# Attention steps of three tiles, with one run of three key tiles of values in each

**Trace summary.** How to read it: one execution, slowest core, us unless ns; L and a number is a source line. 1 busy time by engine, 2 the same in 40 slices (tenths; PEclk the granted TensorE clock), 3 DMA queues, 4 the chain that set the end, 5 groups by cost and what they waited for, 6 DMA issues and landing times.

```text
span 754.7 us, 10926 instructions
## 1 busy us (share of the span) xinstructions
PE 746.6 (99%) x3724; PEld 582.0 (77%) x3724; DVE 481.5 (64%) x897; ACT 433.7 (57%) x785; POOL 179.1 (24%) x176
## 2 busy tenths in 40 slices
PE   8999999999999999999999999999999999999997
PEld 4676666667667888888888888888888888888886
DVE  7977878878767888898889998832223222232223
ACT  6877678677667888776667998842221212121211
POOL 3544454555422444000000444420000000000000
PEclk9999999999999999999999999999999999999999
DMA  7564545543201333000000333310001000010001
GB/s 191 123 155 122 138 104 132 142 108 69 74 1 49 92 99 97 1 0 0 0 0 0 85 106 90 110 31 0 1 1 41 15 0 0 0 56 0 1 1 56
DMA packets 35002, 43.22 MB, mean 57 GB/s; under 512 B 4160, under 2 KB 23312, under 8 KB 34960
## 3 DMA queue, kind: packets, MB, share of 16 engines
q1 hardware_dynamic: 34640, 42.15, 20.5%
q10 hardware_dynamic: 320, 0.53, 0.3%
HBM read 26.61 MB, written 3.15 MB: 39 GB/s over the span
## 4 chain that ended last, share of the span: by engine, by line
PE 96%; DVE 3%; issue 0%; ACT 0%; DVEq 0%
PE y_ps L1029 35%; PE h_ps L954 12%; PE h_ps L956 12%; PE h_ps L955 12%; PE o_ps L934 9%; PE t_ps L916 8%; PE s_ps L906 4%; PE s_ps L902 4%; DVE probs L676 2%; PE p_ps L878 1%; PE o_ps L975 1%; PE p_ps L934 1%; DVE x_lo L697 1%; ACT probs L462 0%; DVE pt_first L691 0%
## 5 line engine op out<-in xcount | busy, mean ns | idle before, releaser
L783 DVE SCALAR_TENSOR_TENSOR t_abs<-t_abs,h_ps 128x512 f32<-128x512 f32 x48 | 33.0, 688 | 187.3 <-ACT t_abs L544 187.3
L954 PE MATMUL h_ps<-x_hi,slot 128*128 (+1 forms) x384 | 149.8, 390 | 0.0
L955 PE MATMUL h_ps<-x_lo,slot 128*128 (+1 forms) x384 | 149.4, 389 | 0.0
L956 PE MATMUL h_ps<-x_hi,slot 128*128 (+1 forms) x384 | 149.4, 389 | 0.0
L544 ACT ACTIVATE t_abs<-h_ps,three_col 128x512 f32<-128x512 f32 x48 | 33.1, 689 | 192.3 <-PE h_ps L956 192.1
L424 POOL TENSOR_TENSOR slot<-w_raw,slot 128x512 fp32r<-128x512 f32 x64 | 81.7, 1295 | 207.8 <-ACT slot L488 207.8
L1029 PE MATMUL y_ps<-g_hi,slot 128*128 128x512 f32 x384 | 126.1, 389 | 0.0
L417 POOL TENSOR_SCALAR probs<-probs,row_inv 128x768 f32<-128x768 f32 x96 | 94.2, 983 | 107.1 <-DVE row_inv L681 107.1
L1029 PE MATMUL y_ps<-slot,g_hi 128*128 128x512 f32 x384 | 118.2, 389 | 0.0
L676 DVE TENSOR_SCALAR_CACHE_REDUCE probs<-s_ps 128x768 f32<-128x768 f32 x96 | 91.7, 956 | 21.5 <-PE t_ps L916 18.7
L462 ACT ACTIVATE probs<-probs,least 128x768 f32<-128x768 f32 x96 | 89.5, 932 | 4.1 <-DVE probs L676 3.3
(11 more groups left out here) (85 smaller groups left out, 1103.9 us busy)
## 6 DMA issues: line engine op xcount, KB each, us to landing
w_raw<-in_moe_w_in SPq DMA_DIRECT2D x32, 256.0 KB, 2.7
w_raw<-in_moe_w_out SPq DMA_DIRECT2D x32, 256.0 KB, 2.7
raw<-in_q SPq DMA_DIRECT2D x16, 192.0 KB, 3.2
v_nat<-in_v SPq DMA_DIRECT2D x16, 192.0 KB, 3.5
raw<-in_k SPq DMA_DIRECT2D x15, 192.0 KB, 3.8
k_main<-q_main SPq DMA_DIRECT2D x15, 192.0 KB, 2.6
k_cross<-q_main SPq DMA_DIRECT2D x15, 192.0 KB, 3.0
k_cross<-q_cross SPq DMA_DIRECT2D x15, 192.0 KB, 2.5
```

Of the source, the lines that this page charges most:

```text
L954: mm(h_ps[b][:, :], w_hi, x_hi[:, kt, cols], start=(kt == 0), stop=False)
L955: mm(h_ps[b][:, :], w_hi, x_lo[:, kt, cols], start=False, stop=False)
L956: last = mm(h_ps[b][:, :], w_lo, x_hi[:, kt, cols], start=False, stop=(kt == KT - 1))
```

**Old kernel.**

| | before |
|---|---|
| time, median of 3 runs | 756.57 us |
| span of the profiled execution | 754.7 us |
| the profiled execution's own time | not given apart; the runs took 756.29 to 756.58 us |
| TensorE busy | 746.6 us (99%) |
| VectorE, ScalarE, GpSimd busy | 481.5, 433.7, 179.1 us |
| granted TensorE clock | 1.00 in each stretch read |
| clamp of one tile (L676), mean | 956 ns |
| transposes' wait for GpSimd, 100 to 200 us | 4.3 us in 7 waits |
| values' wait for x_lo, 100 to 200 us | 1.3 us in 4 waits |

**Computes.**

```python
q_bits = (einsum('bhsd,dk->bhsk', q, proj) > 0);  k_bits = (einsum('bhsd,dk->bhsk', k, proj) > 0)
mask = q_bucket[:, :, :, None] == k_bucket[:, :, None, :]      # buckets made of the bits
scores = where(mask, q @ k.T / sqrt(D), -1e9);  attn = softmax(scores)
x = attn @ v                                     # (1536 tokens, 512)
h = x @ w_in0;   x = rational(h) @ w_out0        # d_ff = 2048
h = x @ w_in1;   out = (h * clip(h + 3, 0, 6) / 6) @ w_out1
```

**Change tried.** From the second pair on a half is two steps of three tiles instead of three steps of two. On TensorE a step is now scores, scores, transposes of n-3, three key tiles of values, transposes of n-2, scores, transposes of n-1. `project` stands behind the first transposes, in front of the values. On the other engines the third tile's work is added, and `split_hi`, `split_lo`, `upper_x`, `lower_x`, `threshold` and the early weights' split get new places.

```diff
 # TensorE
-            def two_tiles(i, j):
+            def three_tiles(i, u, g):
                 scores(h, i, u, n, j, t)
                 scores(h, i, u, n + 1, j + 1, t + 1)
+                turn_probs(n - 3)
                 if j == 0 and i + 1 < PAIRS:
                     project(i + 1, 0)
                     project(i + 1, 1)
-                turn_probs(n - 3)
-                if i >= 1:
-                    weigh(i - 1, u, WEIGH_AT[t])
+                weigh(i - 1, u, tuple(range(GROUP * g, GROUP * (g + 1))))
                 turn_probs(n - 2)
+                scores(h, i, u, n + 2, j + 2, t + 2)
+                turn_probs(n - 1)
 # ScalarE
-            def two_tiles(i, j):
-                if t == 0 and h >= 3:
-                    upper_x(h - 3)
+            def three_tiles(i, u, g):
                 if n > 2 * TILES:
                     take_turned(n - 4)
-                if n == 2 * TILES:
-                    split_hi(3)
-                if t == SPLIT_AT and h + 2 < NHEAD:
-                    split_hi(h + 2)
+                    exponentials(n - 1, j - 1)
+                exponentials(n, j)
                 take_turned(n - 3)
-                exponentials(n, j)
                 exponentials(n + 1, j + 1)
-                if early_half(i, j):
-                    f, half = early_half(i, j)
-                    split_weights(0, f, (half,))
+                if g == 0:
+                    if h == 2:
+                        split_hi(3)
+                    if h + 2 < NHEAD:
+                        split_hi(h + 2)
+                if g == 1:
+                    if early_slot(i) is not None:
+                        split_weights(0, early_slot(i), (u,))
+                    upper_x(h - 2)
+                take_turned(n - 2)
 # VectorE
-            def two_tiles(i, j):
-                invert(n - 1, j - 1)
-                clamp(n, j)
-                if t == 0 and h >= 3:
-                    lower_x(h - 3)
-                clamp(n + 1, j + 1)
+            def three_tiles(i, u, g):
+                if g == 0 and h >= 3:
+                    lower_x(h - 3)
+                clamp(n, j)
+                clamp(n + 1, j + 1)
+                invert(n - 1, j - 1)
                 take_turned(n - 3)
                 invert(n, j)
-                if n == 2 * TILES:
-                    split_lo(3)
-                if j == 0 and i + 1 < PAIRS:
-                    threshold(i + 1)
-                if t == SPLIT_AT and h + 2 < NHEAD:
-                    split_lo(h + 2)
+                if g == 0:
+                    if h == 2:
+                        split_lo(3)
+                    if u == 0 and i + 1 < PAIRS:
+                        threshold(i + 1)
+                    if h + 2 < NHEAD:
+                        split_lo(h + 2)
                 take_turned(n - 2)
+                clamp(n + 2, j + 2)
+                invert(n + 1, j + 1)
+                take_turned(n - 1)
 # the tail, ScalarE
             take_turned(NTILE - 4)
-            upper_x(2 * PAIRS - 3)
+            exponentials(NTILE - 1, NTILE - 1)
             take_turned(NTILE - 3)
```

More of the change, by code:

```diff
@@ L53, in bucket_attention_and_two_mlps @@
     SCALE = float(D) ** -0.5
-    WEIGH_AT = {0: (0, 1), 2: (2, 3), 4: (4, 5)}
-    SPLIT_AT = 2
     SETS = 3
@@ L59, in bucket_attention_and_two_mlps @@
     EARLY_PAIR = PAIRS - 1 - EARLY_SLOTS
-    EARLY_AT = (4, 6)
     QC = 1.0 + 1e-6
@@ L243, in bucket_attention_and_two_mlps, with early_slot @@
         first_halves = (slice(0, HALF), slice(HALF, SEQ))
[L245 to L249, removed]
+        def early_slot(i):
+            return i - EARLY_PAIR if EARLY_PAIR <= i < EARLY_PAIR + EARLY_SLOTS else None
         def output_complete(engine, passes, d):
@@ L425, in split_weights @@
                                             slots[f][:, j, 0, :].bitcast(F32), ALU.subtract).then_inc(w_lo_made, 1)
[L427 to L434, removed]
-                        split_weights(0, f, (half,))
-            normalise(NTILE - 1, NTILE - 1)
+            for n in range(NTILE):
+                i, j = divmod(n, 2 * TILES)
+                u, t = divmod(j, TILES)
+                normalise(n, j)
+                if t == 3 and early_slot(i) is not None:
+                    split_weights(0, early_slot(i), (u,))
             for f in range(EARLY_SLOTS, FT):
@@ L488, in split_weights @@
                     nc.scalar.activation(slots[f][:, j, 0, :], w_raw[j][:, :], ACT.Copy).then_inc(w_hi_made, 1)
-            def two_tiles(i, j):
-                h, n = 2 * i + j // TILES, 2 * TILES * i + j
-                t = j % TILES
-                if t == 0 and h >= 3:
-                    upper_x(h - 3)
+            def three_tiles(i, u, g):
+                h, j = 2 * i + u, TILES * u + GROUP * g
+                n = 2 * TILES * i + j
                 if n > 2 * TILES:
                     take_turned(n - 4)
-                if n == 2 * TILES:
-                    split_hi(3)
-                if t == SPLIT_AT and h + 2 < NHEAD:
-                    split_hi(h + 2)
+                    exponentials(n - 1, j - 1)
+                exponentials(n, j)
                 take_turned(n - 3)
-                exponentials(n, j)
                 exponentials(n + 1, j + 1)
-                if early_half(i, j):
-                    f, half = early_half(i, j)
-                    split_weights(0, f, (half,))
+                if g == 0:
[5 more added lines that the diff above has]
+                    if early_slot(i) is not None:
+                        split_weights(0, early_slot(i), (u,))
+                    upper_x(h - 2)
+                take_turned(n - 2)
             def first_tile(n):
@@ L527, in _ @@
             for i in range(1, PAIRS):
-                for j in range(0, 2 * TILES, 2):
-                    two_tiles(i, j)
+                for u in range(2):
+                    three_tiles(i, u, 0)
+                    three_tiles(i, u, 1)
             act.wait_ge(poly_in, 32)
@@ L958, in hidden @@
                     last.then_inc(h_done, 1)
-            def two_tiles(i, j):
-                u, t = divmod(j, TILES)
-                h, n = 2 * i + u, 2 * TILES * i + j
+            def three_tiles(i, u, g):
+                h, j, t = 2 * i + u, TILES * u + GROUP * g, GROUP * g
+                n = 2 * TILES * i + j
                 scores(h, i, u, n, j, t)
                 scores(h, i, u, n + 1, j + 1, t + 1)
+                turn_probs(n - 3)
                 if j == 0 and i + 1 < PAIRS:
```

**After the run.** Run time went up by 0.53%.

The changed kernel takes 760.63 us (760.44 to 760.74, four runs) against 756.49 us for the kernel before in the same comparison: a ratio of 1.0053, 95% interval 1.0039 to 1.0068. It is slower by 4.1 us.

The account below looks back on a forecast made before the run. The prediction took TensorE, busy 99% of the span, to bound the changing stage: 756.6 - 7.5 saved + 14 added = 763 us, range 750 to 769; faster 0.27, same 0.06, slower 0.67.

Parts of the forecast that it names:

- What the longer runs of values save: TensorE's three-tile steps: 6.32 us instead of 6.48, 0.16 saved in each of 28 steps, 4.5 us.
- Short waits that go away: Short waits that some steps of the kernel before show on TensorE may give back another 3 us.
- What the late splits cost: In a half's first step TensorE's last transposes wait for late splits and copies; with second-step costs, together about 14 us.
- an odd head's first step: The chain ends about 8.0 us after the step's start, TensorE arrives at 6.65: some 1.4 us waiting, six heads.
- an even head: First steps of the six even heads: 0.5 to 1 us of waiting, since the dots hide part of it.
- Weight copies and x_hi in second steps: In the second steps of halves, weight copies and x_hi may cost 2 us more.
- strongest way to the other side: Splits find uncounted slack and transposes never wait, so it ends at about 750 us; faster was given 0.27.

**Why the prediction was right.**

The forecast was 763 us, slower, in a range of 750 to 769; measured were 760.63 us, slower. Its three terms, each against what the runs showed:

**What the longer runs of values save: 4.5 us forecast, 4.3 measured.** A plain step of three tiles was put at 6.32 us and takes 6.32 to 6.33; three tiles took 6.48 before. Over 28 steps that is 28 × 0.155 = 4.3 us. The parts are visible in the timelines. Transposes that lead into values take 0.75 us to the next start, transposes between scores 0.57; the last pair of value matmuls takes 0.42 to the next start, one inside a run 0.32. So one entry and one exit cost some 0.28 us more than neighbours of one kind, and there are 14 fewer of each: 3.9 of the 4.3 us. The Trainium skill, "TensorEngine Tiling (Array Packing)", section "Key Properties", says that changing the tiling mode drains TensorE. The value matmuls use half the columns (128*64 in the rows), the transposes around them 128, so the 0.28 us fits; no run here separates a drain from other costs of the switch.

**Short waits that go away: 3 us forecast, 2.7 measured.** In the kernel before, the half's first steps took 5.25 us with dots and 4.55 without, where a plain one took 4.32: 7.4 us in all (6 × 0.93 + 8 × 0.23). Of this the dots themselves are 0.78 us six times; the rest, 2.7 us, were waits in each half's first step, some of them for x_lo. In a three-tile half without splits they are gone (6.33 us).

**What the late splits cost: 14 us forecast, 11 measured.** The forecast let the upper split of a half's first step hold VectorE's lower split, that the copy behind it, and that TensorE's last transposes. This is the main cause of the outcome. In a half's first step ScalarE made the upper split of the head after next only after three exponentials; VectorE's lower split waited for it, up to 1.5 us, and the copy behind it in VectorE's queue freed the PSUM half that the step's last transposes needed. The number that shows it: with the upper split alone put back in front of the exponentials, and every other part of the change kept, the kernel took 751.45 us, 9.2 us less than the changed kernel and 5.1 us less than the kernel before in that comparison (756.55 us). With VectorE's lower split alone moved to the next step it took 754.28 us, so most of the price was VectorE's wait and a smaller part ScalarE's own late copy. With only the x_lo subtraction moved out of the chain it took 758.38 us: a link, not the cause.

The term was too large by 3 us. For an odd head's first step the forecast said 1.4 us of waiting; measured were 1.02 to 1.19. That it came so near is in part luck, since both times that it was taken from were too late. The forecast let the chain end about 8.0 us after the step's start and TensorE arrive there at 6.65, which lies behind the end of the forecast's own step of 6.32. In one odd head's first step of the changed kernel (start 154.87) the transposes that need the copy began 7.04 us after the start, at 161.91, and in a step that waits for nothing they would begin at about 6.04, an estimate from the kernel with the upper split in front (there the last transposes of such a step, start 148.17, begin at 153.93 and take 0.57, and the ones meant are the second half). So the chain was put too late by 1.0 us and TensorE's arrival by 0.6. For an even head, with the dots in the step, 0.5 to 1 was forecast; measured were 0.23 to 0.41 in five of them, since first steps took 7.34 to 7.52 us whether 0.78 us of dots lay in them or not, and 1.58 in the very first, which has two splits.

Weight copies and x_hi in second steps were put at 2 us and cost 0.2 on balance. Each of eight second steps was 0.17 longer for them, but the chain of VectorE and ScalarE did not start later for it. Counted from the start of the next first step, the second exponential came at 2.32 us, where without weights in front it came at 2.50, and the wait was 0.17 shorter: a half took 13.85 us with and without weights. With the upper split in front, where that wait is gone, the weights do show: halves with them took 12.82 us and halves without 12.65, dots left aside, 1.3 us in eight.

The sums close. Waiting in the changed kernel's stage: 28 plain steps are 177.2 us, the stage took 192.8, so 15.6 us are extra; 4.7 of them are dots, 10.9 are waits (9.5 in first steps, 1.4 in second steps). Before: 42 plain steps are 181.5, the stage took 188.8, 7.3 extra, of which 4.7 are dots and 2.6 to 2.7 waits. So 4.3 us and about 2.6 us were gained and 10.9 lost: 4.0 us slower in this stage, as the traces show.

The gain of the new TensorE order is therefore real, and the loss comes from where the other engines' programs were put around it. The forecast's strongest way to the other side, that the splits find slack and it ends at about 750 us, did not happen in this order; the 751.45 us show that the slack was there for the upper split, in front of the second exponential. The place of the dots, in front of the values, was not run apart. In the changed kernel the wait hides them; with the upper split in front they cost 0.78 us, the difference between 7.11 and 6.33.

**What to carry to other kernels.**

When the steps of the bottleneck engine are regrouped, write down for each other engine which operation its next copy stands behind, and follow that chain across engines to the moment at which the bottleneck needs the buffer back. An operation that nobody needs for a long time (here a split for the head after next) belongs where its engine waits anyway, not between a late result and an early need. And compare step lengths by distances between starts: a step whose length doesn't change when 0.78 us of work is added to it is set by something else, and a delay in one step that the next step gives back has cost nothing.

**What the runs showed of the hardware.**

TensorE's row of busy time hides such waits: it went from 746.6 to only 745.4 us, and the idle time in front of the transposes sums up to 5.7 us in the changed kernel, while the starts show 11 us of waiting. The modelled ends of the matmuls before them cover the difference, as in the odd head's first step that starts at 154.87: 0.54 us of idle time stand in front of its late transposes, and the starts show 1.0.

GpSimd's normalisations took 983 ns on average before and 910 after. Those beside VectorE's lower split took longer. For the normalisations from 100 to 200 us (duration min/median/max in ns), first in the changed kernel, then in the one with the upper split in front:

```profile
L412 POOL TENSOR_SCALAR probs<-probs,row_inv x43: 904/910/918, 100.2 to 197.1; 128x768 f32<-128x768 f32 x43
```

```profile
L412 POOL TENSOR_SCALAR probs<-probs,row_inv x46: 904/906/1725, 99.9 to 198.3; 128x768 f32<-128x768 f32 x46
```

In the changed kernel the late split starts when the normalisations are over (in the same step the split starts at 160.37, and two normalisations, 1.79 us together, end at 160.35), and none is slow. In the other the lower split itself took 1.47 us at 152.10, beside two normalisations that took 2.49 us together from 151.86 on. The Trainium skill, "SBUF — State Buffer", section "SBUF: two separate sides", describes a port pair that VectorE, with two SBUF inputs, and GpSimd hold exclusively in turn; the rows fit that. It set no step's length here: that first step took 6.33 us, as long as a plain one.
